# Loads in pieces, fused row turns in the recurrence, and a routing step that forms six index columns first

## The diff under test

1. Loads of the recurrence: each load of `AT`, `BT`, `KT`, `U` and of later `P` is issued as four DMAs instead of one, each load of `RV` and `Vd` as two. The bytes and their order stay the same, and the consumer still waits for all pieces.
2. Rows: the identity for each pair of heads is laid beside the gate and noise weights in `wx` (104 x 4 x 96), so one matmul for each of four head groups gives both the turned row and a part of the logits. The four parts are added on GpSimd. ScalarE copies `xo` in one operation and the 64 parts in another.
3. `Bk` and `Kk` are rings of six chunks instead of eight.
4. Routing: `noise` is loaded with the constants at the start. `highs` is formed for the first 6 of its 62 columns before `lows`, and for the other 56 behind it; the 48 matmuls run twice, first on the 6 columns (the first three tiles), then on the 56. The first three tiles' gathers wait for the first pass alone.

```diff
-                sp.dma_start(RV[:, b3, :, :, :], rvE[k]).then_inc(q[f"l_r{b3}"], 16)
-                sp.dma_start(Vd[:, b2, :, :, :], vG[k]).then_inc(q[f"l_g{b2}"], 16)
+                for p in range(2):
+                    sp.dma_start(RV[:, b3, p, :, :], rvE[k][:, p]).then_inc(q[f"l_r{b3}"], 16)
+                for p in range(2):
+                    sp.dma_start(Vd[:, b2, p, :, :], vG[k][:, p]).then_inc(q[f"l_g{b2}"], 16)
...
+            def wide_a(s):
+                for c in range(4):
+                    sp.dma_start(AT[:, s % 3, c, :, :], aE[s][:, c]).then_inc(q[f"l_a{s % 3}"], 16)
...
-                sp.dma_start(U[:, s % 3, :, :], wE[s]).then_inc(q[f"l_u{s % 3}"], 16)
+                for h in range(4):
+                    sp.dma_start(U[:, s % 3, 4 * h:4 * h + 4, :], wE[s][:, 4 * h:4 * h + 4, :]).then_inc(q[f"l_u{s % 3}"], 16)
...
+            def logits(s):
+                pool.wait_ge(q["a_row"], 4 * s + 4)
+                tt(LGh[:, :, :], LGp[:, :, 0:2, :].rearrange("p b h e -> p b (h e)"),
+                   LGp[:, :, 2:4, :].rearrange("p b h e -> p b (h e)"), ALU.add).then_inc(q["g_lh"], 1)
+                pool.wait_ge(q["g_lh"], s + 1)
+                tt(LG[:, s:NT:NS_, :], LGh[:, :, 0:2 * E], LGh[:, :, 2 * E:], ALU.add).then_inc(q["g_lg"], 1)
...
-                act.dma_start(RV[:, b3, :, :, :], rvE[k]).then_inc(q[f"l_r{b3}"], 16)
-                act.dma_start(Vd[:, b2, :, :, :], vG[k]).then_inc(q[f"l_g{b2}"], 16)
+                for p in range(2):
+                    act.dma_start(RV[:, b3, p, :, :], rvE[k][:, p]).then_inc(q[f"l_r{b3}"], 16)
+                for p in range(2):
+                    act.dma_start(Vd[:, b2, p, :, :], vG[k][:, p]).then_inc(q[f"l_g{b2}"], 16)
...
-                for h in range(2):
-                    copy(xo[:, b % 2, :].rearrange("p (g h d) -> p g h d", h=2, d=D)[:, :, h, :],
-                         ps[:, 4 + b % 2, 0:416].rearrange("p (g m) -> p g m", g=4)[:, :, 64 * h:64 * h + D], None)
-                copy(LG[:, b * NS_ + s, :], ps[:, 4 + b % 2, 416:432], "a_row")
+                if s and b == 0:
+                    act.wait_ge(q["g_lg"], s)
+                both = ps[:, 4 + b % 2, 0:4 * XW].rearrange("p (g m) -> p g m", g=4)
+                copy(xo[:, b % 2, :].rearrange("p (g m) -> p g m", g=4), both[:, :, 0:2 * D], None)
+                copy(LGp[:, b, :, :], both[:, :, 2 * D:], "a_row")
...
-                o = 4 + b % 2
                 for h in range(4):
-                    turn(ps[:, o, EP * h:EP * h + EP], xT[0:EP, b, h, :], unit)
-                for h in range(4):
-                    m = mm(ps[:, o, 416:432], xT[0:EP, b, h, :], wgn[:, h, :], start=(h == 0), stop=(h == 3))
+                    m = mm(ps[:, 4 + b % 2, XW * h:XW * h + XW], xT[0:EP, b, h, :], wx[:, h, :], start=True, stop=True)
...
-            for j in range(2):
-                pe.wait_ge(q["r_hi"], j + 1)
-                for i in range(NT):
-                    if i % 12 == 0:
-                        pe.wait_ge(q["r_lo"], 2 * j + i // 12 + 1)
-                    m = mm(ps[3][:, 0:NHI], lows[:, j, i, :], highs[:, j, i, :], start=(j + i == 0), stop=(j * i == NT - 1))
-            m.then_inc(q["r_Q"], 1)
+            for z, h in enumerate((slice(0, NH0), slice(NH0, NHI))):
+                pe.wait_ge(q["r_hi"], z + 1)
+                for j in range(2):
+                    for i in range(NT):
+                        if z == 0 and i % 12 == 0:
+                            pe.wait_ge(q["r_lo"], 2 * j + i // 12 + 1)
+                        m = mm(ps[3 + 3 * z][:, h], lows[:, j, i, :], highs[:, j, i, h], start=(j + i == 0), stop=(j * i == NT - 1))
+                m.then_inc(q["r_Q"], 1)
...
+                    act.wait_ge(q["r_Q"], 1)
+                    nc.scalar.activation(src[:, 0:NH0], ps[3][:, 0:NH0], ACT.Copy).then_inc(q["r_src0"], 1)
...
-            pool.wait_ge(q["r_src"], 1)
+            pool.wait_ge(q["r_src0"], 1)
             for i in range(NTS):
+                if i == NH0 // NS:
+                    pool.wait_ge(q["r_src"], 1)
...
+            columns(slice(0, NH0), NH0)
             for j in range(2):
...
+            columns(slice(NH0, NHI), NHI - NH0)
...
-            dve.wait_ge(q["r_Q"], 1)
-            nc.vector.tensor_copy(src[:, :], ps[3][:, 0:NHI]).then_inc(q["r_src"], 1)
+            dve.wait_ge(q["r_Q"], 2)
+            nc.vector.tensor_copy(src[:, NH0:], ps[6][:, NH0:NHI]).then_inc(q["r_src"], 1)
```

More of the change, by code:

```diff
@@ L31 @@
 NK = S // CH
+RT = 6
 EP = 64 + D
@@ L34 @@
 E = 8
+XW = 2 * D + 2 * E
 F1 = 1024
@@ L41, with stage_a @@
 KE = [(0, 128), (128, 128), (256, 64)]
-def stage_a(nc, st, wE, wR, aE, bE, kE, rvE, vG, cst, wgh, lscr, tscr, xrow):
+def stage_a(nc, st, wE, wR, aE, bE, kE, rvE, vG, cst, wgh, noise, lscr, tscr, xrow):
     ctx = ExitStack()
@@ L58, in stage_a @@
         Wend = sb("Wend", [EP, 3, 16])
-        wgn = sb("wgn", [EP, 4, 2 * E])
+        wx = sb("wx", [EP, 4, XW])
+        LGp = sb("LGp", [128, NB, 4, 2 * E])
+        LGh = sb("LGh", [128, NB, 4 * E])
         P = sb("P", [EP, 16, SC + 1])
@@ L65, in stage_a @@
         RV = sb("RV", [EP, 3, 2, 16, CH])
-        Bk = sb("Bk", [128, 2, 4, NB, 2, D])
-        Kk = sb("Kk", [128, 2, 4, 4, 2, D])
+        Bk = sb("Bk", [128, RT, NB, 2, D])
+        Kk = sb("Kk", [128, RT, 4, 2, D])
         Vd = sb("Vd", [128, 2, 2, 4, NB * D])
@@ L88, in stage_a @@
                  "o_S o_y p_X p_Gv p_G p_Str p_P p_tok p_rows p_PT p_S p_y p_Gp "
[L89 removed]
+                 "a_X a_gv a_G a_S0 a_Pn a_tok a_row a_PT a_S a_Gp g_lg g_lh g_lk g_gv g_gp").split()
         q = {n: sem(n) for n in names}
@@ L127, in suffix_in, with wide_b, wide_k @@
                 sp.wait_ge(q["v_end"], s)
-                sp.dma_start(P[:, :, :], wR[s]).then_inc(q["l_p"], 16)
+                for h in range(4):
+                    sp.dma_start(P[:, 4 * h:4 * h + 4, :], wR[s][:, 4 * h:4 * h + 4, :]).then_inc(q["l_p"], 16)
+            def wide_a(s):
+                for c in range(4):
+                    sp.dma_start(AT[:, s % 3, c, :, :], aE[s][:, c]).then_inc(q[f"l_a{s % 3}"], 16)
+            def wide_b(s):
+                for c in range(4):
+                    sp.dma_start(BT[:, s % 2, c, :, :], bE[s][:, c]).then_inc(q[f"l_b{s % 2}"], 16)
+            def wide_k(s):
+                for c in range(4):
+                    sp.dma_start(KT[:, s % 2, c, :, :], kE[s][:, c]).then_inc(q[f"l_k{s % 2}"], 16)
             def wide(s):
-                sp.dma_start(AT[:, s % 3, :, :, :], aE[s]).then_inc(q[f"l_a{s % 3}"], 16)
-                sp.dma_start(BT[:, s % 2, :, :, :], bE[s]).then_inc(q[f"l_b{s % 2}"], 16)
-                sp.dma_start(KT[:, s % 2, :, :, :], kE[s]).then_inc(q[f"l_k{s % 2}"], 16)
+                wide_a(s)
+                wide_b(s)
+                wide_k(s)
             def decays(s):
-                sp.dma_start(U[:, s % 3, :, :], wE[s]).then_inc(q[f"l_u{s % 3}"], 16)
+                for h in range(4):
+                    sp.dma_start(U[:, s % 3, 4 * h:4 * h + 4, :], wE[s][:, 4 * h:4 * h + 4, :]).then_inc(q[f"l_u{s % 3}"], 16)
             def out_half(s, j):
@@ L171, in _ @@
             decays(0)
-            sp.dma_start(BT[:, 0, :, :, :], bE[0]).then_inc(q["l_b0"], 16)
-            sp.dma_start(AT[:, 0, :, :, :], aE[0]).then_inc(q["l_a0"], 16)
-            sp.dma_start(KT[:, 0, :, :, :], kE[0]).then_inc(q["l_k0"], 16)
+            wide_b(0)
+            wide_a(0)
+            wide_k(0)
             decays(1)
@@ L179, in _ @@
             suffix_in(1)
-            sp.dma_start(AT[:, 1, :, :, :], aE[1]).then_inc(q["l_a1"], 16)
-            sp.dma_start(BT[:, 1, :, :, :], bE[1]).then_inc(q["l_b1"], 16)
-            sp.dma_start(KT[:, 1, :, :, :], kE[1]).then_inc(q["l_k1"], 16)
+            wide_a(1)
+            wide_b(1)
+            wide_k(1)
             chunk(0)
@@ L218, in make_A @@
             def make_A(s, j):
-                pool.wait_ge(q[f"l_a{s % 3}"], 16 * (s // 3 + 1))
+                pool.wait_ge(q[f"l_a{s % 3}"], 64 * (s // 3 + 1))
                 pool.wait_ge(q["v_U"], 4 * (s + 1))
@@ L224, in make_B @@
             def make_B(s, j):
-                pool.wait_ge(q[f"l_b{s % 2}"], 16 * (s // 2 + 1))
+                pool.wait_ge(q[f"l_b{s % 2}"], 64 * (s // 2 + 1))
                 pool.wait_ge(q["v_P"], 4 * (s + 1))
@@ L230, in make_K @@
             def make_K(s):
-                pool.wait_ge(q[f"l_k{s % 2}"], 16 * (s // 2 + 1))
+                pool.wait_ge(q[f"l_k{s % 2}"], 64 * (s // 2 + 1))
                 pool.wait_ge(q["v_P"], 4 * (s + 1))
@@ L262, in _ @@
             make_K(1)
+            def logits(s):
[4 more added lines that the diff above has]
+                tt(LG[:, s:NT:NS_, :], LGh[:, :, 0:2 * E], LGh[:, :, 2 * E:], ALU.add).then_inc(q["g_lg"], 1)
             for k in range(NK):
                 s, c = slot(k)
+                if c == 2 and s:
+                    logits(s - 1)
                 mask_gv(k)
@@ L275, in _ @@
                 mask_gp(k)
```

(50 more changed lines are left out.)

15 lines of the change are left out of this document (6 added, 9 removed).

## What the kernel has to compute

```python
for t in range(S):                                  # 768 steps, 32 states of 40x40
    y[:, :, t] = np.einsum('bhd,bhde->bhe', rt, state)
    Sa = np.einsum('bhde,bhe->bhd', state, at)
    state = state * wt[:, :, None, :] - np.einsum('bhd,bhe->bhde', Sa, bt) \
            + np.einsum('bhd,bhe->bhde', vt, kt)
x = y.transpose(0, 2, 1, 3).reshape(3072, 320)

logits = x @ w_gate                                 # 8 experts
noisy = logits + np.log1p(np.exp(x @ w_noise)) * noise
# the two best experts of each token, softmax of the two as weights
out[mask] += weight * (np.maximum(x[mask] @ w1[e], 0.0) @ w2[e])   # w1 320x1024, w2 1024x320

h = out @ w_in                                      # 320x2048
result = np.maximum(0.01 * h, h) @ w_out
```

## The kernel as it stood

| What | us |
|---|---|
| Profiled execution, its time / span | 1533.03 / 1531.2 |
| Busy PE / DVE / ACT / POOL | 1326.6 / 924.7 / 656.6 / 293.3 |
| Recurrence, from 130 to 530 us of the span: PE busy, DVE busy | 342.5, 245.8 of 400 |
| From 590 to 660 us (end of recurrence, routing): PE busy, DVE busy | 27.8, 34.3 of 70 |
| Mean granted TensorE clock, 130 to 200 us / 590 to 660 us | 0.72 / 0.52 |
| DVE, one operation on half of `highs` (128x1488) / on a quarter of `lows` (128x1536) | 1.71 / 1.71 |
| Beginning of the first operation on `highs` | 629.93 |
| End of the logarithm (ACT L1010) in the routing | 612.49 |
| First gather of rows (POOL L1033) begins | 647.74 |

### Profiler output for the unedited kernel

The page is one execution under the profiler, slowest core; times in us unless marked ns, Lnnn a source line. Parts: engine busy times, 40 slices in busy tenths (PEclk is TensorE's granted clock), DMA queues, the critical chain, the costliest instruction groups (busy, mean ns, idle before and its releaser), DMA issues. The chain is left out here.

```text
span 1531.2 us, 40858 instructions
## 1 busy us (share of the span) xinstructions
PE 1326.6 (87%) x16862; PEld 1206.5 (79%) x16862; DVE 924.7 (60%) x1605; ACT 656.6 (43%) x1476; POOL 293.3 (19%) x240
## 2 busy tenths in 40 slices
PE   3449978788988787379999999999976999999998
PEld 3337766576877676379999999999975988988887
DVE  5867568464653700867888788878844455354443
ACT  2323333333433332156767676767642333333332
POOL 3405234151521112020101011111014020120000
PEclk9966688677678887589999999999997999999999
DMA  6844563736442320268686868787822010110000
GB/s 154 196 94 117 119 163 103 154 103 138 110 105 72 99 79 21 64 207 266 214 266 222 266 212 266 222 258 221 265 89 73 14 52 22 31 51 17 0 18 18
DMA packets 142114, 197.64 MB, mean 129 GB/s; under 512 B 60859, under 2 KB 115259, under 8 KB 138971
## 3 DMA queue, kind: packets, MB, share of 16 engines
q1 hardware_dynamic: 126815, 149.75, 34.4%
q10 hardware_dynamic: 9891, 27.97, 6.3%
q0 software_dynamic: 5280, 18.03, 4.2%
HBM read 171.40 MB, written 24.31 MB: 128 GB/s over the span
## 5 line engine op out<-in xcount | busy, mean ns | idle before, releaser
L324 DVE TENSOR_TENSOR prod<-Tl,Lt 128x1 f32<-128x1 f32 (+30 forms) x186 | 145.2, 780 | 82.9 <-DMA Lt<-lscr 76.9
L1237 DVE TENSOR_TENSOR gf<-psM,low 128x512 f32<-128x512 f32 x96 | 66.4, 691 | 178.8 <-ACT low L1275 178.8
L1275 ACT ACTIVATE low<-psM 128x512 f32<-128x512 f32 x96 | 57.5, 599 | 242.1 <-PE psM L1333 242.1
L951 PE MATMUL psE<-w2h,hh 128*128 128x320 f32 x496 | 155.7, 314 | 0.0
L953 PE MATMUL psE<-w2h,hl 128*128 128x320 f32 x496 | 153.3, 309 | 0.0
L952 PE MATMUL psE<-w2l,hh 128*128 128x320 f32 x496 | 153.2, 309 | 0.0
L936 PE MATMUL psE<-xh,w1h 128*128 128x256 f32 x496 | 141.1, 284 | 1.9 <-DVE xh L787 1.9
L937 PE MATMUL psE<-xl,w1h 128*128 128x256 f32 x496 | 140.9, 284 | 0.0
L938 PE MATMUL psE<-xh,w1l 128*128 128x256 f32 x496 | 140.9, 284 | 0.0
L1033 POOL DMA_INDIRECT xs<-xrow,src x62 | 60.4, 973 | 414.0 <-PE psE L920 370.1
L787 DVE TENSOR_TENSOR w2l<-w2t,w2h 128x320 fp32r<-128x320 f32 x248 | 122.2, 493 | 10.9 <-ACT w2h L782 10.8
(11 more groups left out here) (181 smaller groups left out, 3234.9 us busy)
## 6 DMA issues: line engine op xcount, KB each, us to landing
w2t<-in_w_dram SPq DMA_DIRECT2D x31, 1280.0 KB, 6.7
w1t<-in_w_dram SPq DMA_DIRECT2D x31, 1024.0 KB, 8.9
w1t<-in_w_dram SPq DMA_DIRECT2D x62, 256.0 KB, 9.5
Vd<-in_vG_dram ACTq DMA_DIRECT2D x22, 640.0 KB, 6.0
ysort<-ys SPq DMA_DIRECT2D x31, 320.0 KB, 4.9
RV<-in_rvE_dram ACTq DMA_DIRECT2D x22, 416.0 KB
U<-in_wE_dram SPq DMA_DIRECT2D x6, 838.5 KB
BT<-in_bE_dram SPq DMA_DIRECT2D x6, 832.0 KB
```

The source lines that it names most:

```text
L324: mark(nc.vector.tensor_tensor(prod[:, 0:t, 0:t], Tl[:, 0:t, CH - t:CH], Lt[:, t:t + 1, CH - t:CH].to_broadcast([128, t, t]), ALU.mult))
L951: mm(o, hh[:, f, sl], w2h[:, f, :], start=(f == 0), stop=False)
```

## Forecast, written ahead of the run

The prediction took TensorE's in-order stream, busy 342.5 of 400 us, to bound the recurrence. Its terms, 9 (rows) + 2 (last rows) + 3.9 (routing with noise), made 15 us: 1525 us, between 1508 and 1541.

## Timing with the edit

Faster: a run takes 2.7% less time than it did.

The changed kernel takes 1495.43 us (median of four runs, 1491.9 to 1499.73) against 1537.45 us before (four runs, 1528.86 to 1545.16). The ratio is 0.9729, with a 95% interval of 0.9668 to 0.9791. A second measurement on another occasion gave 1491.59 us, ratio 0.971 (0.9669 to 0.9752). The forecast was 1525 us, in a range of 1508 to 1541. Ratios and ranges here leave out single slow runs, more than 1.5% above the fastest of the same kernel; medians are of all runs.

What follows compares the result with a forecast made beforehand.

Steps and rivals of the forecast that it cites:

- the term for the loads: Recurrence loads: splitting moves the same bytes and every reader waits for all pieces; counted as nothing.
- the term for the rows: Recurrence rows: fused matmuls drop the transposes, 0.6 us for each of 20 turns, 12 us, of which 9 counted.
- the step that failed: Recurrence loads in pieces: same bytes, readers wait for all pieces, so no gain counted.
- the second step that failed: TensorE in the recurrence: turn and gate product priced from the trace before, 1.74 us together for one batch.
- Its allowance of 3 us for other waits: Recurrence rows: of 12 us of dropped transposes only 9 counted, since some becomes another wait.
- The last rows: Last block, where nothing hides the turns: the end of the stage should come 2 us earlier.
- the noise: Routing: noise arrives 1.3 us after the logarithm is done; this goes, included in the 3.9 us.
- the routing: Six columns first: first gather about 5.6 us earlier, but second pass delays transposes; 3.9 us gained, noise included.
- The way to the other side: Chunk chain: extra ScalarE issues and longer SyncE lists lose 30 us against 15 gained, 1555 us; over 1% slower: 0.10.
- The forecast's rival: Chunk chain: ScalarE's and SyncE's DMA issues land on it, 0.66 us in each of 22 chunks; 1555 us, chance 0.10.

Runs made afterwards that it cites:

- the old products: Changed kernel with TensorE's four transposes and four 16-column gate products a batch again, ScalarE's copies and GpSimd's sums as changed: 1513.69 us, ratio 0.9883.

## Looking back

### Why the prediction was wrong

The kernel gained 42 us (1537.45 to 1495.43 us; ratio 0.9729, interval 0.9668 to 0.9791), where 12 to 15 us were forecast. The direction and the list of mechanisms but one were right; the term for the loads was set to zero and measured 19 to 24 us, and the term for the rows was 9 us and measured 13 to 26. (TensorE's busy time from 130 to 530 us was 342.15 us, not 342.5, which changes nothing.)

**The loads in pieces: the step that failed.** The forecast counted nothing for issuing each large load as four DMAs, since the bytes are the same and every reader waits for all pieces. That reasoning takes the rate of a load for given. It was not: the main cause of what was missed is that loads with short rows moved faster, 290 GB/s instead of 211 between 112 and 118 us. With all loads whole again the changed kernel took 1514.5 us (0.9864), with only SyncE's large ones whole 1509.8 us (0.9816), against 1491.6 to 1495.4 (0.971 and 0.973). And the pieces alone, on the old kernel, together with the earlier noise, gave 1511.4 us (0.982), 27 us less than before. This is one of the two main causes of the gain. The reason is the length of the contiguous row: cut into four DMAs by partitions, so that rows stay 8 KB, SyncE's loads went at 193 GB/s in the same 6 us and the kernel took 1511.2 us, just like with these loads whole; cut into four by columns, with rows of 2 KB, the kernel took 1491.6 us on the same occasion. A packet of 8192 B took 576 ns; one of 2048 B took 111 ns, so four of them 444. The sign was in the trace before: its DMA engines were 88 to 94% busy in the bursts while moving only 184 to 211 GB/s, and the expert weights, in packets of 1280, 4096 and 5120 B, went at up to 266 GB/s on the page. Busy engines at a low rate are a question, and the forecast did not ask it.

Beside it: the Trainium skill, "DMA: Bandwidth & Descriptors", section "Bandwidth", has the rule to batch DMAs to 1 MiB or more for 75% of peak. No load of the recurrence reached that size, but the whole ones of 0.8 MB moved at 211 GB/s and the quarters of 0.2 MB at 290 (193 where they kept rows of 8 KB), so here the length of the row counted and not the size of the DMA, and the measurement decides.

How the faster loads shorten a chunk is only partly shown. About 3 us come before the first result: it stands at 131.0 to 134.3 us in the four kernels with large loads whole, at 134.3 with pieces by partitions, and at 126.6 to 131.4 in the twelve with quarters by columns. Behind it, loading U and P whole (1502.3 us) and loading AT, BT and KT whole (1501.7 us) each cost about half. TensorE's idle time in the recurrence is 75 us in the changed kernel and 85 with all loads whole; but with the pieces by partitions it is 76, so this is not the whole way either. Hardly any of it is a wait that the profile puts down to a load: most is without a named releaser, 51 and 59 us with quarters against 66 and 68 with whole loads. VectorE's wait for U, the first suspect, does not seem to be it: letting its scans wait for their own quarter took 6.6 us off that wait and gained nothing (1494.7 us). Which wait carries the loads to the end stays open.

**The rows: direction right, size short.** The forecast kept eight passes of TensorE a batch for the fused product (the turned row and the logits in one matmul) and dropped the transposes, 12 us, and counted 9, since some of it would become another wait. The work was priced nearly right: 34.6 us for 20 batches with TensorE's old work, 20.5 with the fused products, 14.1 less.

But putting the old rows back cost 13 to 17 us in a first measurement (1508.1 us, 0.9818) and 22 to 26 us in one with more runs (1517.1 us, 0.9881), while adding the four transposes as pure extra work to the changed kernel cost by its middle only 1 to 9 us (1499.3 and 1500.2 us, 0.9738 and 0.9762). What makes the difference is not ScalarE: its two old copies of the rows cost nothing that shows (1494.6 us), and TensorE's old work with the new copies cost as much as the old rows whole (1513.7 us, 0.9883). The granted clock goes with it: over all runs and the whole span it was 0.910 and 0.913 in the changed kernel, 0.909 and 0.911 with the transposes added, 0.894 with the 16-column gate products, 0.885 to 0.891 before. Single traces scatter more (0.81 and 0.86 between 130 and 560 us in two of the kernel with transposes added), and TensorE's busy time in the recurrence follows them: for 10148 matmuls 379.7 us at 0.81 and 360.2 at 0.86 with the transposes added, and for as many 384.2 at 0.80 with the old products.

The forecast priced everything at the clock that it found, 0.70 to 0.81 by stretch, and this was the second step that failed. Its allowance of 3 us for other waits was short as well: on the old kernel the fused rows (with the early noise) took 29.5 us off TensorE's busy time, and 19.9 us of these came back as idle time. The two errors partly cancel. The fused rows are the other main cause, 13 to 26 us. That the products change the clock, and the clock the time, is the reading that fits; why wide products would raise it is not shown.

Beside it: the Trainium skill, "TensorE: Matmul & The Clock Gate", section "What's actually happening", knows two levels, 1.2 and 2.4 GHz, the higher for a busy engine. The two levels agree with the traces (0.50 and 1.00 alone occur). But between 112 and 118 us in the changed kernel TensorE was busy for 5.82 of 6 us by its records and granted 0.50, so busy time alone, as the profile counts it, does not tell the level here.

**The last rows, the noise and the routing: right.** Forecast were 2 us for the last rows, and 3.9 us for the earlier noise and for forming six index columns first, 5.9 together. The way from the last result to the first expert transposes fell from 60.72 to 54.22 us, 6.5. That the second pass of matmuls would hold back the transposes, though the gather began earlier, was seen ahead and happened: the pass ends at 620.6 us, the transposes begin at 620.43. With the old order put back the stretch was 57.3 us, so the order gives 3.1 and the rest 3.4. In the total the order does not show (1496.3 us without it). The rings of six chunks instead of eight were never put back alone, so what they cost or give is open; the three parts above leave little room for them.

**The way to the other side did not happen.** The forecast's rival was a loss: ScalarE's two further issues a chunk and SyncE's longer lists were feared with up to 30 us. ScalarE still idled 3.3 us before each copy of X. With the chunk's loads whole again, so with two issues less, the kernel took 1505.1 us, not less than 1495.

### What to carry to other kernels

When the DMA engines are 90% busy in a burst, look at how many GB/s they move and at the length of a row: here 8 KB rows went at about 180 to 210 GB/s and 2 KB rows at 280 to 290, and cutting along the row, not across the partitions, was worth 19 to 24 us for all loads in a stage that no load seemed to bound. On a stretch where the granted clock swings between its two levels, price a change of TensorE's stream by an experiment: transposes of some 12 to 14 us cost 1 to 9 us when added, and 18 to 27 when the fused products also gave way to narrow ones. Measure such a stage with many runs, since they scatter by 1 to 2%, and do not rest on one trace for the clock.

### What the hardware showed that was not expected

- A packet of 8192 B took 576 ns, one of 4096 B 239 ns and one of 2048 B 111 ns in loads of the same tensors: 14.2, 17.2 and 18.4 B/ns. Among these the rate falls with the length, most from 4 to 8 KB. It is not length alone: in the expert phase packets of 5120 B took 232 ns, 22 B/ns.
- Four transposes a batch, 0.6 us of TensorE each time, added to an engine that is busy 83% of the stage, cost by the middle of two measurements 1 to 9 us for 24 batches and not 14, which the intervals do not fully exclude.
- Gate products with 16 moving columns cost as much time a pass (272 ns mean, 22.2 us for 160) as with 96 (280 ns, 20.5 us for 160). With transposes and narrow products the mean granted clock of the span was 0.894, with transposes and fused products 0.909 and 0.911, and the kernel took 1513.7 against 1499.3 and 1500.2 us.
- Work taken off TensorE came back in part as idle time: with the fused rows on the old kernel its busy time fell by 29.5 us and its idle time rose by 19.9.
